# Attention scores of three wide tiles in three passes of split queries and keys

### What is the reference?

```python
scores = scale * np.matmul(q, k.transpose(0, 1, 3, 2))
mask = block_i >= block_j                      # blocks of 64 positions
scores = np.where(mask, scores, -1000000000.0)
scores = scores - np.max(scores, axis=-1, keepdims=True)
attn = np.exp(scores)
attn = attn / (np.sum(attn, axis=-1, keepdims=True) + 1e-09)
x = np.matmul(attn, v)                         # -> [2304, 512]
h = x @ w_in;  x = (h * np.tanh(softplus(h))) @ w_out
xn = x / rms(x) * rms_g
out = (silu(xn @ w_gate) * (xn @ w_val)) @ w_out2
```

### What was edited?

The scores of tiles 3, 2 and 1 of every pair but the first are computed from queries and keys that are split into a high and a low part in float32r, in three passes (high x high, high x low, low x high) in place of a float32 matmul. ScalarE writes the high parts of columns 0 to 511 with a second copy out of PSUM, GpSimd those of the last 64 columns and the low parts of all 576. Tile 0 and the last rows keep the float32 matmul. The keys of the next pair are transposed, and copied out, one step earlier: behind the scores of the third item, with both ScalarE copies ahead of that item's exponentials. GpSimd's loop runs two pairs longer, and its other work is placed anew in it.

```diff
--- before.py
+++ after.py
@@ -161,6 +161,8 @@
         prob3 = sb("prob3", [P, 2, 4 * P], at=attn)
         qT = [sb(f"qT{i}", [P, S], at=attn) for i in range(2)]
         kT = [sb(f"kT{i}", [P, S], at=attn) for i in range(2)]
+        qHL = [sb(f"qHL{i}", [P, 2, S], F32R, at=attn) for i in range(2)]
+        kHL = [sb(f"kHL{i}", [P, 2, S], F32R, at=attn) for i in range(2)]
         raw_v = [sb(f"raw_v{i}", [P, 5, 2, BLK], at=attn) for i in range(2)]
         raw_k = [sb(f"raw_k{i}", [P, 5, 2, BLK], at=attn) for i in range(2)]
         raw_q = [sb(f"raw_q{i}", [P, 5, 2, BLK], at=attn) for i in range(2)]
@@ -202,7 +204,7 @@
         flat = ps[:].rearrange("p b n -> p (b n)")
         PVB = 7
 
-        (PT1, PT0, PT4A, PT4B, QUERIES, PV4, PT3A, PT3B, KEYS, PT2A, PT2B), USES = range(11), 11
+        (PT1, PT0, PT4A, PT4B, QUERIES, KEYS, PV4, PT3A, PT3B, PT2A, PT2B), USES = range(11), 11
 
         def ring(g, use):
             return 4 + (USES * g + use) % 3
@@ -225,6 +227,8 @@
         tail_out = sem("tail_out")
         q_out = sem("q_out")
         k_out = sem("k_out")
+        qk_tail = sem("qk_tail")
+        qk_low = sem("qk_low")
         scores_ready = sem("scores_ready")
         max_done = sem("max_done")
         exp_done = sem("exp_done")
@@ -526,22 +530,36 @@
                 pool.wait_ge(op_high, 4 - i)
                 low(xt[i][:, 1], xr[i][:], xt[i][:, 0], op_low)
 
-            for g in range(PAIRS):
-                if g == PAIRS - 1:
+            def split_qk(g):
+
+                pool.wait_ge(tail_out, g + 1)
+                for full, split in ((qT[g % 2], qHL[g % 2]), (kT[g % 2], kHL[g % 2])):
+                    pool.tensor_tensor(split[:, 0, 512:S], full[:, 512:S], zero[:, 0:1].broadcast_to([P, S - 512]), ALU.add)\
+                        .then_inc(qk_tail, 1)
+                for full, split, ready in ((qT[g % 2], qHL[g % 2], q_out), (kT[g % 2], kHL[g % 2], k_out)):
+                    pool.wait_ge(ready, g + 1)
+                    pool.wait_ge(qk_tail, 2 * g)
+                    pool.tensor_tensor(split[:, 1], full[:], split[:, 0].bitcast(F32), ALU.subtract).then_inc(qk_low, 1)
+
+            for g in range(PAIRS + 2):
+                if g + 1 < PAIRS:
+                    split_qk(g + 1)
+                if g == PAIRS + 1:
                     weight_sums(3)
-                scale_x(g)
-                if g in (2, 3):
-                    first_weights(g - 2)
-                if g in (4, 14):
-                    weight_sums(1 + g // 14)
-                if g == 6:
+                if g >= 2:
+                    scale_x(g - 2)
+                if g in (4, 5):
+                    first_weights(g - 4)
+                if g in (6, 15):
+                    weight_sums(1 + g // 15)
+                if g == 8:
                     first_block(0)
-                if g == 9:
+                if g == 12:
                     first_block(1)
-                if g == 10:
+                if g == 13:
                     first_sums()
-                if g in (11, 12):
-                    first_operand(12 - g)
+                if g in (14, 15):
+                    first_operand(15 - g)
             for n in range(4, ALL):
                 weight_sums(n)
 
@@ -567,12 +585,17 @@
 
             def queries_out(g):
                 act.wait_ge(q_ps, g + 1)
-                act.activation(qT[g % 2][:, 0:512], ps[:, ring(g - 1, QUERIES)], ACT.Copy, scale=0.125)\
-                    .then_inc(q_out, 1)
+                copied = act.activation(qT[g % 2][:, 0:512], ps[:, ring(g - 1, QUERIES)], ACT.Copy, scale=0.125)
+                if g:
+                    copied = act.activation(qHL[g % 2][:, 0, 0:512], ps[:, ring(g - 1, QUERIES)], ACT.Copy, scale=0.125)
+                copied.then_inc(q_out, 1)
 
             def keys_out(g):
                 act.wait_ge(k_ps, g + 1)
-                act.activation(kT[g % 2][:, 0:512], ps[:, ring(g - 1, KEYS)], ACT.Copy).then_inc(k_out, 1)
+                copied = act.activation(kT[g % 2][:, 0:512], ps[:, ring(g - 1, KEYS)], ACT.Copy)
+                if g:
+                    copied = act.activation(kHL[g % 2][:, 0, 0:512], ps[:, ring(g - 1, KEYS)], ACT.Copy)
+                copied.then_inc(k_out, 1)
 
             queries_out(0)
             keys_out(0)
@@ -581,9 +604,8 @@
                 exp_item(g, 1)
                 if g + 1 < PAIRS:
                     queries_out(g + 1)
+                    keys_out(g + 1)
                 exp_item(g, 2)
-                if g + 1 < PAIRS:
-                    keys_out(g + 1)
                 exp_item(g, 3)
 
             def guess_both(q):
@@ -1136,6 +1158,8 @@
                     tr = pe.transpose(ps[:, ring(g - 1, KEYS), P * t:P * t + P], raw_k[g % 2][:, t], ident[:])
                 tr.then_inc(k_ps, 1)
 
+            PASSES = ((0, 0), (0, 1), (1, 0))
+
             def scores(g, i):
                 par, b = g % 2, 2 * (i % 2)
 
@@ -1143,6 +1167,7 @@
                 if i == 0:
                     pe.wait_ge(q_out, g + 1)
                     pe.wait_ge(k_out, g + 1)
+                    need(pe, qk_low, 2 * g)
                 if i == 3:
                     pe.wait_ge(tail_out, g + 1)
                     for a, w, bank in ((0, 512, 2), (512, 64, 3)):
@@ -1158,6 +1183,13 @@
                         rows = slice(64 * p, 64 * p + 64)
                         pe.matmul(ps[:, b + p, c0 + w - BLK:c0 + w], mask_rows[rows], mask_cols[rows], start=t > 0,
                                   stop=False, skip_group_check=True)
+                    if t and g:
+                        for m, (x, y) in enumerate(PASSES):
+                            for p in range(2):
+                                rows = slice(64 * p, 64 * p + 64)
+                                mm = pe.matmul(ps[:, b + p, c0:c0 + w], qHL[par][rows, x, P * t:P * t + P],
+                                               kHL[par][rows, y, 0:w], start=False, stop=m == 2, skip_group_check=True)
+                        continue
                     for p in range(2):
                         rows = slice(64 * p, 64 * p + 64)
                         mm = pe.matmul(ps[:, b + p, c0:c0 + w], qT[par][rows, P * t:P * t + P], kT[par][rows, 0:w],
@@ -1184,7 +1216,6 @@
                                        pT4[:, j, 64 * p:64 * p + 64], start=j == 0, stop=j == 4, skip_group_check=True)
                 mm.then_inc(pv_done, 1)
 
-            PASSES = ((0, 0), (0, 1), (1, 0))
 
             def multiply(n, bank, k, x, start):
 
@@ -1376,20 +1407,21 @@
                     scores(g, 2)
                 else:
                     fifth_product(0)
+                if more:
+                    need(pe, pT_out, n + 7)
+                    keys(g + 1)
+                    pe.wait_ge(tail_out, g + 2)
                 if last:
                     pe.wait_ge(pT_out, n + 8)
                     pv_last(g - 1)
                 if cur:
                     pe.wait_ge(exp_done, 4 * g + 1)
                     if more:
-                        pe.wait_ge(tail_out, g + 2)
+                        pe.wait_ge(q_out, g + 2)
                     probT(g, 3, 0, ring(g, PT3A), 0).then_inc(pT_ps, 1)
                     if more:
-                        pe.wait_ge(q_out, g + 2)
+                        pe.wait_ge(k_out, g + 2)
                     probT(g, 3, 1, ring(g, PT3B), 0).then_inc(pT_ps, 1)
-                if more:
-                    need(pe, x_last, g)
-                    keys(g + 1)
 
                 if cur:
                     scores(g, 3)
```

### Where does the old version spend its time?

The page is one execution under the profiler, slowest core; times in us unless marked ns, Lnnn a source line. Parts: engine busy times, 40 slices in busy tenths (PEclk is TensorE's granted clock), DMA queues, the critical chain, the costliest instruction groups (busy, mean ns, idle before and its releaser), DMA issues.

```text
span 957.7 us, 17388 instructions
## 1 busy us (share of the span) xinstructions
PE 942.3 (98%) x6382; PEld 859.4 (90%) x6382; DVE 658.7 (69%) x998; ACT 535.5 (56%) x979; POOL 285.5 (30%) x280
## 2 busy tenths in 40 slices
PE   8999999999999999999999999999999999999997
PEld 5766667689999999999999999998899998999986
DVE  4888888876647465574857648877779868676543
ACT  4555555456644576445866457556567555665433
POOL 0133314726500156001550015650045620255100
PEclk9999999999999999999999999999999999999999
DMA  6464645426311452214422143331153221423022
GB/s 124 109 167 113 164 120 133 123 80 189 99 56 56 137 171 68 66 44 172 136 68 66 46 170 107 89 99 55 54 190 100 88 66 45 132 85 95 20 67 66
DMA packets 157889, 96.62 MB, mean 101 GB/s; under 512 B 65264, under 2 KB 141168, under 8 KB 157808
## 3 DMA queue, kind: packets, MB, share of 16 engines
q1 hardware_dynamic: 156464, 94.96, 34.2%
q10 hardware_dynamic: 1344, 0.56, 0.3%
HBM read 81.27 MB, written 14.22 MB: 100 GB/s over the span
## 4 chain that ended last, share of the span: by engine, by line
PE 82%; DVE 6%; ACT 4%; issue 3%; DMA 3%; POOL 1%; SPq 0%; ACTq 0%; DVEq 0%
PE ps L1193 32%; PE ps L1305 18%; PE ps L1317 12%; PE ps L1169 4%; PE ps L1176 4%; PE ps L1163 4%; PE ps L1151 2%; PE ps L1183 1%; DVE wHL L922 1%; ACT wHL L614 1%; DMA wop<-in_moe_w_in 1%; PE ps L1366 1%; DVE wHL L927 1%; PE ps L1136 1%; DMA wop<-in_moe_w_gate 1%
## 5 line engine op out<-in xcount | busy, mean ns | idle before, releaser
L1193 PE MATMUL ps<-xt,wHL 128*128 128x384 f32 x1440 | 255.1, 326 | 0.7 <-ACT u L664 0.7
L1193 PEld LDWEIGHTS ps<-xt,wHL 128*128 128x128 f32 x1440 | 237.0, 189 | 1.4 <-ACT u L664 1.3
L1193 PE MATMUL ps<-xb,wHL 128*128 128x384 f32 x1080 | 198.8, 327 | 2.0 <-DVE col L994 1.6
L475 POOL TENSOR_TENSOR wop<-wop 128x256 f32<-128x256 f32 x60 | 56.4, 939 | 462.1 <-DMA wop<-in_moe_w_val 219.8
L1305 PE MATMUL ps<-uHL,wo 128*128 128x384 f32 x1152 | 189.2, 326 | 0.3 <-DVE uHL L1028 0.2
L1305 PEld LDWEIGHTS ps<-uHL,wo 128*128 128x128 f32 x1152 | 187.2, 189 | 1.4 <-issue 0.9
L1193 PEld LDWEIGHTS ps<-xb,wHL 128*128 128x128 f32 x1080 | 178.7, 189 | 5.3 <-DVE col L994 4.9
L1028 DVE TENSOR_TENSOR uHL<-u,uHL 128x768 fp32r<-128x768 f32 x84 | 80.5, 958 | 100.9 <-ACT uHL L712 100.9
L712 ACT ACTIVATE uHL<-u 128x768 fp32r<-128x768 f32 x84 | 70.6, 840 | 136.9 <-PE ps L1305 75.0
L1317 PE MATMUL ps<-wo,uHL 128*128 128x512 f32 x648 | 141.5, 379 | 0.3 <-DVE uHL L1028 0.3
L1317 PEld LDWEIGHTS ps<-wo,uHL 128*128 128x128 f32 x648 | 122.0, 189 | 18.4 <-DVE uHL L1028 1.5
(11 more groups left out here) (118 smaller groups left out, 1158.7 us busy)
## 6 DMA issues: line engine op xcount, KB each, us to landing
wo_raw<-in_moe_w_out SPq DMA_DIRECT2D x84, 256.0 KB, 2.7
wop<-in_moe_w_in SPq DMA_DIRECT2D x48, 256.0 KB, 3.3
wop<-in_moe_w_gate SPq DMA_DIRECT2D x36, 256.0 KB, 3.4
wop<-in_moe_w_val SPq DMA_DIRECT2D x36, 256.0 KB, 3.2
xr<-x_scratch SPq DMA_DIRECT2D x12, 384.0 KB, 5.1
x_scratch<-x2sb SPq DMA_DIRECT2D x6, 768.0 KB, 3.3
xr<-x_scratch SPq DMA_DIRECT2D x6, 768.0 KB, 8.1
out_x<-osb SPq DMA_DIRECT2D x17, 256.0 KB, 3.0
```

The lines of the kernel that those rows point to most:

```text
L1193: mm = pe.matmul(ps[:, bank, 0:N], wHL[n % 2][:, k, b, i * P:(i + 1) * P], alternate(x[:, a, i]), start=start and i == 0 and m == 0, stop= ...
```

### How long did it take before?

| | before |
|---|---|
| time, median of 3 runs | 960.26 us |
| profiled execution, its own time | 959.47 us |
| its span | 957.7 us |
| PE busy | 942.3 us (98%) |
| DVE busy | 658.7 us (69%) |
| ACT busy | 535.5 us (56%) |
| POOL busy | 285.5 us (30%) |
| granted TensorE clock, mean | 0.999 |

### What was expected?

It took PE to run almost without a gap in attention, half of each period in step with VectorE, and later stages as PE-bound; 2.3 us gained, 0.5 lost: 960.3 to about 958.5 us, range 953.5 to 966.

### Faster or slower?

Slower: a run takes 0.54% more time than it did.

| | before | after |
|---|---|---|
| time, median of 11 runs | 960.65 us | 966.41 us |
| range | 956.96 to 964.57 | 963.99 to 968.72 |
| ratio, 95% interval | | 1.0054 (1.0034 to 1.0074) |
| profiled execution, its own time | 959.47 us | 965.43 us |
| its span | 957.7 us | 963.6 us |

The account below looks back on a forecast made before the run.

Parts of the forecast that it names:

- three passes for three quarters of four: Attention scores on PE: three passes save 0.21, 0.16 and 0.11 us on the three tiles, 0.48 us per pair.
- 0.32 were forecast: Attention, per pair: 0.21 us passes down the VectorE chain, 0.11 is on PE itself, nothing of the 0.16 arrives.
- The feared case: Split passes of the two heads do not overlap: loss near 0.96 us per pair, 974 us; over 1% slower had chance 0.10.
- gave back 0.15 to 0.2 us per turn: Second half of probT of tile 3 waits for ScalarE's fourth copy, ending near 124.7: 0.15 to 0.2 us per pair lost.
- the term of 15 x (0.32 - 0.17) = 2.3 us: Attention stage: gain per pair less what ScalarE's added copies give back, 2.3 us gained in all.
- They fit, with 1.4 us to spare: GpSimd's low parts, about 1.3 us each, last until about 126.7; the next pair's scores are due at 128.1.
- 0.5 us lost once: GpSimd's preparation of the first MLP operand, two pairs later, ends just about when PE wants it: 0.5 us lost.

### Why was the prediction wrong?

The median rose from 960.65 to 966.41 us, by 5.8 us (ratio 1.0054, interval 1.0034 to 1.0074), where 958.5 us against 960.3, no real change, was forecast. The main cause: GpSimd's preparation of the first feed-forward weights and operands, single instructions of up to 3.44 us, was moved two turns later and behind the new split work, and there it runs when VectorE comes to two short steps in the chain that PE waits for, the epsilon on the row sums and the normalisation of the last rows. Each such step ends only with GpSimd's instruction. These two steps took 11.4 us over their undisturbed time in the changed kernel's trace and 2.8 before. The same placement put into the kernel before, with its scores, copies and order of PE untouched, makes it 0.44% slower (interval 0.22 to 0.67%). Cutting GpSimd's long instructions into pieces of 256 or 384 columns, in the same place, brings the loss of 0.54% down to 0.23% (interval 0.05 to 0.41%) and takes 5.32 us off the way from the first pair's normalisation to the last's, which the change had made 7.05 us longer in the traces.

Step by step:

- The prediction took three passes for three quarters of four, and both heads side by side, 0.48 us less per pair. The direction held, the size did not quite: its 0.85, 0.64 and 0.43 us for the four passes are worked out and stand in no row, where the tiles have 1.10, 0.89 and 0.68 us busy per pair, and that busy time fell by 0.16, 0.13 and 0.08, together about 0.36 us. On PE's path the widest tile gave 0.17 us (0.21 forecast), the third 0.08 (0.11), and the middle one nothing, as VectorE is last there. With the scores put back to float32 in the changed kernel the undisturbed turn grows from 11.94 to 12.17 us, so 0.23 us arrive where 0.32 were forecast. The feared case, heads that don't overlap, did not come.
- It gave back 0.15 to 0.2 us per turn, all of it to the wait of tile 3's transposes for ScalarE's second copy of the keys. The sum is 0.23 us and its parts are others: the moved transposes alone, in the kernel before, cost 0.15 us per turn (12.09 us), since PE has one gap of 0.17 us more, and freeing the key bank after the first copy shortens the turn by only 0.07 us. Here the term of 15 x (0.32 - 0.17) = 2.3 us was mis-sized: it is zero, 11.94 us before and after.
- The step that failed is the one on GpSimd: of the split of queries and keys into low parts it said "They fit, with 1.4 us to spare", and of the preparation moved two turns later "0.5 us lost once". Both ask whether GpSimd's result comes in time, and it does: in an undisturbed turn the keys' low parts were ready at 140.47 us and the scores that read them began at 142.20, the last operand was ready at 207.40 us, 2.5 us before PE took it up at 209.94, and PE has no wait for GpSimd between 10 and 215 us. What was not asked is which instruction of another engine is held while GpSimd works. In place of 0.5 us once, the placement alone made the same way, first normalisation to last, 5.50 us longer. The trace of the kernel before had the sign: the normalisation takes 0.52 us in most turns, and 0.96, 1.26 and 1.01 us in three where GpSimd is busy beside it. One of them:

```profile
166.91 1.81 POOL L521 TENSOR_TENSOR xr<-xr 128x768 f32<-128x768 f32 x1
...
167.78 1.26 DVE L839 TENSOR_SCALAR prob<-prob,rinv 128x576 f32<-128x576 f32 x1
```

What the chip does there is shown by the instructions on either side. Over the 16 pairs of the changed kernel (min, median and max duration in ns):

```profile
L851 DVE TENSOR_SCALAR rowsum_eps<-rowsum x16: 159/200/3104, 19.5 to 204.3; 128x8 f32<-128x8 f32 x16
L853 DVE RECIPROCAL prob<-rowsum_eps x16: 202/203/204, 19.7 to 207.5; 128x8 f32<-128x8 f32 x16
L857 DVE TENSOR_SCALAR rowsum_eps<-rowsum x16: 141/143/145, 22.2 to 208.5; 128x1 f32<-128x1 f32 x16
```

The epsilon on 8 columns varies from 0.16 to 3.10 us; the one on a single column never does, though at 120.93 us it ran in the middle of GpSimd's instruction of 118.81 to 122.25. The reciprocal was not held either: at 207.46 us it took its 0.20 us beside GpSimd's instruction of 207.36 to 208.62. The ends fit as well. Of the twelve held steps in this trace ten stand beside GpSimd instructions that the timeline shows one by one: the seven epsilons end 0.02 to 0.04 us after such an instruction, the three normalisations 0.31 or 0.32 us after.

The Trainium skill, SBUF — State Buffer, Who interferes with whom, says that VectorE's second pair of SBUF ports is GpSimd's only pair, that a `tensor_scalar` or copy from SBUF to SBUF can take both pairs, and that whichever of the two engines comes second then waits for the other's whole instruction. The traces agree: 117.23 to 118.75 us against an end of GpSimd's at 118.73, and 204.32 to 207.42 against 207.40. The Trainium skill, VectorE: DVE Perf Modes, What auto-detection actually checks, ties the mode that takes both pairs to a single source and a destination in SBUF, besides a condition on their dimensions. The copy out of PSUM at 120.00 us, which took 1.01 us beside GpSimd (1.02 undisturbed), agrees with it.

What stays open: the kernel before with GpSimd placed as after has 5.50 of the 7.05 us in its turns, and most of the other 1.55 lies in one turn (14.13 us against 12.74), where in the changed kernel the next pair's epsilon is held as well. By ratio the two kernels (1.0044 and 1.0054) can't be told apart. The first normalisation came at 22.55 us in the changed kernel's trace and at 23.93 before; no run explains that, and with its scores in float32, its key bank freed early or GpSimd's work in pieces the changed kernel had it at 24.68, 24.14 and 24.69, so the early one may be this execution's alone. Why the moved transposes bring a gap of 0.17 us was not tried.

### What carries over to other kernels?

Before moving work on GpSimd, list VectorE's copies and tensor-scalar steps between SBUF and SBUF that stand on a critical chain, and see which of them falls beside the new place: eight numbers per partition can wait as long as the longest GpSimd instruction. If they can't be kept apart, cut GpSimd's long instructions into pieces; that took back more than half of the loss here (0.54% to 0.23%). And a cheaper matmul is worth only what the chain lets through: of about 0.36 us less busy time per turn 0.23 arrived, and the work that made it possible cost as much.

### What did the runs show of the hardware?

- A VectorE step of 0.16 us took 3.10 us beside a GpSimd instruction of 3.44 us; the reciprocal of the same 8 columns stayed between 0.202 and 0.204 us in all 16 pairs, and a tensor-scalar step on one column between 0.141 and 0.145.
- Between GpSimd's back-to-back tensor operations of 384 columns VectorE got in after 0.22 us; behind three fills of GpSimd in a row a small copy waited until all had ended, 5.14 us.
- A wait can cost twice: in one execution PE, held by VectorE to 1.45 busy us of 3.40, found TensorE's granted clock at half (0.50) for over 2 us, and that turn was 1.43 us longer than the same turn of the changed kernel, whose clock stood at 1.00.
